# A new order for roundings, seeds and sums on ScalarE and VectorE around three borders between stages

### What is the reference?

```python
# attention in chunks of 64 tokens, 4 batches, 8 heads, 576 tokens, 64 columns per head
scores = scale * q_c @ k_c.T
attn = softmax(scores)                      # over the 64 keys of the chunk
x = (attn @ v_c), laid out as (2304, 512)
# gated product, 512 -> 1536 -> 512
x = ((x @ w_a) * (x @ w_b)) @ w_out
# four experts, 512 -> 1024 -> 512
p = domain_probs / domain_probs.sum(-1)
out = sum over e of p[:, e] * (relu(x @ w1[e]) @ w2[e])
```

### Which lines change?

Three places are touched, and in each the same instructions run in another order. In the third stage of the first third, `g` blocks 9 and 10 are rounded on ScalarE ahead of the sums of the last `w_out` unit; on VectorE the rest of block 9 is made ahead of these sums, and that of block 10 between them and their rests. In the last half expert of the first third (w = 7), ScalarE seeds bank C before it saves `t` and rounds the second half of `w2`, and rounds `XA12` after the first hidden block; VectorE makes the sums `XS3` and `XS2` after the hidden blocks C11, C22 and C21 and no longer between the halves of `w2`. At the border to the last third, ScalarE rounds `XS4` after the two seeds of bank B of the first pair, and no longer before them.

```diff
--- before.py
+++ after.py
@@ -1225,6 +1225,8 @@
                     else:
                         act.wait_ge(evac, evac_no(T - 1, PH - 1, "a7"))
                     seed_b(Q, s)
+                if T > 1 and j == 0:
+                    round_sum(T, XS4)
                 next_ab(1)
                 next_ab(2)
                 for s in range(2):
@@ -1409,13 +1411,15 @@
                     split_w2(w, 0)
                 else:
                     round_x2(1)
-                for s in range(2):
-                    act.wait_ge(c2_set, 4 * (Q - 1) + 3 + s)
-                    save_t(Q, s)
-                if w:
-                    split_w2(w, 1)
-                if w == PH - 1:
-                    round_sum(1, XA12)
+                def save_ts():
+                    for s in range(2):
+                        act.wait_ge(c2_set, 4 * (Q - 1) + 3 + s)
+                        save_t(Q, s)
+
+                if w < PH - 1:
+                    save_ts()
+                    if w:
+                        split_w2(w, 1)
                 for s in range(2):
                     if w:
                         act.wait_ge(added, TILES * (w - 1) + 5 + s)
@@ -1425,9 +1429,14 @@
                     seed_c(Q, s)
                 if w == 0:
                     round_x2(2)
+                if w == PH - 1:
+                    save_ts()
+                    split_w2(w, 1)
                 for s in range(2):
                     act.wait_ge(p2_made, 2 * Q + s + 1)
                     hi_h("C11", s, ps[:, BA[s], 0:N])
+                if w == PH - 1:
+                    round_sum(1, XA12)
                 for s in range(2):
                     act.wait_ge(c2_set, 4 * Q + s + 1)
                     hi_h("C22", s, c2[:, s, 0, :])
@@ -1535,7 +1544,6 @@
                     act.wait_ge(hw_lo, 7 * V + 7)
                     round_sum(T + 1, XS2)
                     round_sum(T + 1, XS1)
-                    round_sum(T + 1, XS4)
 
             act.wait_ge(warm_set, 1)
             act.activation(scrap[:, :], warm[:, 0:1], ACT.Copy)
@@ -1609,10 +1617,11 @@
                     round_wo(9)
                     round_g(8)
                     round_wo(10)
+                    round_g(9)
+                    round_g(10)
                     round_wo_sums(2)
                     round_wo(11)
-                    for i in range(9, FA):
-                        round_g(i)
+                    round_g(11)
                     for n in range(3):
                         split_w1(0, n)
                     act.wait_ge(x2_made, 1)
@@ -2027,8 +2036,6 @@
                         sum_x(1, XS1)
                         low_sum(1, XA11)
                         split_w2(w, 0)
-                        sum_x(1, XS3)
-                        sum_x(1, XS2)
                         split_w2(w, 1)
                     else:
                         split_w2(w, 0)
@@ -2045,6 +2052,8 @@
                 low_h(w, "C21", 0, c2[:, 0, 1, :])
                 low_h(w, "C21", 1, c2[:, 1, 1, :])
                 if last:
+                    sum_x(1, XS3)
+                    sum_x(1, XS2)
                     low_sum(1, XA12)
                     sum_x(1, XS4)
                 low_h(w, "C12", 0, ps[:, BB[0], 0:N])
@@ -2340,11 +2349,12 @@
                     low_wo(9)
                     low_g(8)
                     low_wo(10)
+                    low_g(9)
                     sum_wo(2)
+                    low_g(10)
                     low_wo_sums(2)
                     low_wo(11)
-                    for i in range(9, FA):
-                        low_g(i)
+                    low_g(11)
                     for n in range(3):
                         split_w1(0, n)
                     low_x2(0, A11, xr(0))
```

### What does the profiler show before the change?

One profiled execution on the slowest core, in us unless ns is written; L12 is line 12 of the kernel. 1 busy time (PEld: TensorE's weight loads), 2 busy tenths in 40 slices (PEclk: granted clock), 3 DMA queues, 4 the chain that ended last, 5 costly groups with the idle time before them and its releaser, 6 DMA issues.

```text
span 1190.8 us, 18862 instructions
## 1 busy us (share of the span) xinstructions
PE 1172.9 (98%) x7648; PEld 1131.8 (95%) x7648; DVE 860.6 (72%) x1148; ACT 502.0 (42%) x868; POOL 0.7 (0%) x6
## 2 busy tenths in 40 slices
PE   8999999999999999999999999999999999999997
PEld 7999988899999889999999999999999999999997
DVE  5786879887878883367877777797346677777787
ACT  6555454455445552235444344344233533333332
POOL 0000000000000000000000000000000000000000
PEclk9999999999999999999999999999999999999999
DMA  7296784898777699838777777648894877676761
GB/s 268 95 360 236 283 324 180 319 345 339 301 297 277 261 408 359 316 132 328 299 270 266 279 281 260 244 162 279 254 362 167 339 264 264 248 263 250 263 239 54
DMA packets 73163, 319.56 MB, mean 268 GB/s; under 512 B 7340, under 2 KB 13812, under 8 KB 56692
## 3 DMA queue, kind: packets, MB, share of 16 engines
q1 hardware_dynamic: 73076, 318.35, 72.4%
HBM read 221.81 MB, written 96.51 MB: 267 GB/s over the span
## 4 chain that ended last, share of the span: by engine, by line
PE 88%; DVE 5%; DMA 3%; ACT 2%; issue 1%; SPq 1%; DVEq 0%; ACTq 0%
PE ps L670 29%; PE ps L672 28%; PE ps L671 28%; DMA kept_w<-w 1%; DMA kept_wo<-wo_lone 1%; PE ps L680 1%; PE ps L699 1%; PE ps L707 1%; PE ps L688 1%; DMA kept_w<-lone 1%; DVE wo_three L1640 0%; ACT wo_three L1100 0%; PE ps L743 0%; DVE x L1640 0%; SPq L453 0%
## 5 line engine op out<-in xcount | busy, mean ns | idle before, releaser
L670 PE MATMUL ps<-x,wab 128*128 128x384 f32 x504 | 169.3, 336 | 0.6 <-ACT ps L1100 0.5
L672 PE MATMUL ps<-x,wab 128*128 128x384 f32 x504 | 168.4, 334 | 0.0
L671 PE MATMUL ps<-x,wab 128*128 128x384 f32 x504 | 168.4, 334 | 0.0
L1100 ACT ACTIVATE hw<-xraw 128x768 fp32r<-128x768 f32 x112 | 94.9, 847 | 163.3 <-DVE xraw L2116 80.7
L1100 ACT ACTIVATE ps<-ps 128x384 f32<-128x384 f32 (+1 forms) x184 | 91.5, 502 | 162.8 <-PE ps L672 159.9
L670 PE MATMUL ps<-hw,w2s 128*128 128x384 f32 x448 | 151.6, 338 | 0.0
L670 PE MATMUL ps<-x,w1s 128*128 128x384 f32 x448 | 151.5, 338 | 0.0
L672 PE MATMUL ps<-x,w1s 128*128 128x384 f32 x448 | 149.8, 334 | 0.0
L672 PE MATMUL ps<-hw,w2s 128*128 128x384 f32 x448 | 149.8, 334 | 0.0
L671 PE MATMUL ps<-hw,w2s 128*128 128x384 f32 x448 | 149.7, 334 | 0.0
L671 PE MATMUL ps<-x,w1s 128*128 128x384 f32 x448 | 149.7, 334 | 0.0
(11 more groups left out here) (198 smaller groups left out, 2262.8 us busy)
## 6 DMA issues: line engine op xcount, KB each, us to landing
wab<-kept_ab SPq DMA_DIRECT2D x70, 512.0 KB, 4.7
w1s<-kept_w SPq DMA_DIRECT2D x32, 1024.0 KB, 6.3
w2s<-kept_w SPq DMA_DIRECT2D x16, 2048.0 KB, 7.5
w1s<-kept_w SPq DMA_DIRECT2D x16, 1536.0 KB, 6.1
w2s<-kept_w SPq DMA_DIRECT2D x16, 1536.0 KB, 6.3
kept_ab<-wab SPq DMA_DIRECT2D x42, 512.0 KB, 5.4
raw<-in_w SPq DMA_DIRECT2D x16, 1024.0 KB, 10.6
kept_w<-w SPq DMA_DIRECT2D x16, 1024.0 KB, 13.0
```

Source lines behind the costliest of these rows:

```text
L670: pe.matmul(dst, stat(HI), mov(HI), start=first, stop=False, skip_group_check=True)
L671: pe.matmul(dst, stat(HI), mov(LO), start=False, stop=False, skip_group_check=True)
L672: return pe.matmul(dst, stat(LO), mov(HI), start=False, stop=last, skip_group_check=True)
L1100: return act.activation(dst, src, ACT.Copy)
```

### How long did it take before?

| What | Value |
|---|---|
| Median of three runs | 1194.07 us (1192.29 to 1195.15) |
| The profiled execution, its span | 1192.56 us, 1190.8 us |
| Busy: TensorE matmul, VectorE, ScalarE | 1172.9, 860.6, 502.0 us |
| TensorE's longest wait on VectorE's rest of `gs` | 2.7 us |
| TensorE's waits on ScalarE's seeds | 1.8 us in two, the longer 1.3 us at 413.10 |
| Matmul row of 128x384, mean | 334 to 338 ns |

### Faster or slower?

About level: a run takes 0.42% less time than it did.

The changed kernel takes 1189.09 us (median of seven runs, 1187.54 to 1191.28), the kernel before in the same session 1195.15 us (seven runs, 1192.29 to 1198.47). The ratio is 0.9958, with a 95% interval of 0.994 to 0.9976: of 1194.07 us that is 5.0 us less, between 2.9 and 7.2 us. The two medians lie 6.1 us apart; the ratio is not their quotient, which is 0.9949 and lies inside the interval. A gain given in us behind a ratio is the one by the ratio. The forecast was 1189.2 us.

What follows compares the result with a forecast made beforehand. TensorE was taken to bound the kernel, busy 1172.9 of 1190.8 us. The terms 2.4 + 1.9 + 0.6 = 4.9 us take 1194.1 to 1189.2 us, with a range of 1186.8 to 1191.8 us.

Steps and rivals of the forecast that it cites:

- The third stage, forecast 2.4 us: Third stage: the 2.70 us wait before block 9 of g goes; the write to the store's buffer limits the gain to 2.4 us.
- the 4.4 us of the forecast: Third stage: TensorE gets 4.4 us earlier to its end, by the 2.70 us wait and 1.7 us of clock fall.
- the clock's term: Third stage, after the old wait: clock at 0.94 then 0.72 over two stretches of 5 us, costing 1.7 us.
- a case beside it: Third stage: if the new S2 wait of about 2 us drops the clock, 1.7 us are lost again, giving 1190.9 us.
- The last half expert, forecast 1.9 us: Last half expert: two 0.96 us sums leave VectorE's path ahead of the hidden blocks; TensorE comes 1.9 us earlier.
- The last border, forecast 0.6 us: Last border: the 0.52 us wait for the seed goes, with a little of the refill behind it, 0.6 us.
- The strongest way to the other side: XS3 and XS2, behind the hidden blocks, hold up C12 and the output sums; with a clock fall at S2, 1195 us.

### Why was the prediction right in its sum, and where a term was off?

The main cause of the outcome: the kernel is bound by TensorE, and the change took waits for ScalarE and VectorE out of its list which no other wait replaced in full. In the profiled executions three stretches of TensorE's list became 2.84 us (third stage), 1.69 us (last half expert) and 0.79 us (last border) shorter, 5.3 us together; the rest of the list is as long as before, but for the opening, where nothing was changed. The measured ratio of 0.9958 (0.994 to 0.9976) is about 5.0 us, and the forecast sum was 4.9 us. That these two agree to 0.1 us is luck: the interval is 4.3 us wide, and the medians lie 6.1 us apart. The steady part is about 2.5 us: with the third stage put back into its old order, and only the last half expert and the last border changed, the ratio was 0.9978 (0.9962 to 0.9994), 2.6 us (medians of 1190.44 and 1192.23 us), and the traces give 2.4 us. The other part is the third stage's, about 2.4 us as the difference of the two ratios, give or take 2.9 us, and it is not a fixed size.

**The third stage, forecast 2.4 us: the mechanism was right, the size was counted as a fixed one and isn't.** The forecast said that the wait of 2.70 us for block 9 of `g` goes, that 4.4 us are free with the fall of the clock behind it, and that a new wait of about 2 us for S2 (a sum of blocks, operand of the first product of the experts) takes part of them back, because VectorE may not write the source of S2 before the stores of the sums have landed, and can write it 2.5 us earlier at most. All of this is there. The old wait is in no execution with the new order. The new one was 1.67 us with the whole change and 2.21 us with the third stage changed alone, with VectorE idle for 0.82 and 0.84 us ahead of that write for the last store. In the profiled executions of before and after the write came 2.84 us earlier, counted from the start of the stretch, and the stretch became 2.84 us shorter. A second dependence, which the forecast had missed, stands ahead of it: the split of the first half of `w2` waits for older stores of `w_out`, 0.76 us on ScalarE. With both dependences taken away, that split laid later and nothing else but the third stage changed, the kernel took 1188.57 us against 1192.23 us (ratio 0.9966, 4.1 us, between 2.4 and 5.8), and TensorE had no wait left there. So some 4 us are freed, near the 4.4 us of the forecast. Of the 1.69 us by which the same edit brings the source of S2 forward in the changed kernel, 0.82 us are the wait for the last store; how the other 0.87 us divide between the split's wait for stores and its own work was not tested.

On this the Trainium skill, "DMA: Bandwidth & Descriptors", section "Why a DMA increments its semaphore by 16 and not by 1", says that only the full count of a transfer's semaphore means that all of its data has landed. The trace agrees in kind: the store of the lone sum was issued at 165.53 us and took 10.7 us, and VectorE's write came 0.1 us behind its landing.

**The step that failed is the clock's term.** The forecast took the fall of the clock behind the old wait (1.7 us) as a fixed cost that the change removes, and left a fall behind the new wait out of its sum, as a case beside it. Both are matters of the single execution. Behind the old wait of 2.60 to 3.03 us the clock stayed at 1.00 once, fell to 0.94 and 0.72 over two stretches of 5 us once, and to 0.79 and 0.53 twice; the stretch from the last unit made part by part to the first scores of the experts took 143.21, 144.46, 145.78 and 145.97 us in these four. Behind the new wait of 1.67 us it stayed at 1.00 (the same stretch took 141.62 us), and behind that of 2.21 us it fell to 0.66 (143.73 us). Without any fall the third stage gives 143.21 - 141.62 = 1.6 us; with falls on either side one execution can gain 4.4 us or lose 0.5 us.

The mean granted clock of all executions shows what this comes to. With the new order and its wait in place it was 0.9960, both in seven executions of the whole change and in ten of the third stage changed alone. With the two dependences taken away as well it was 0.9974 (ten) and 0.9977 (twelve). With everything in the old order it was 0.9970 (19) and 0.9968 (23). A mean clock lower by 0.001 is 1.2 us of 1190 us, so by estimate the falls behind the new wait cost 1.7 to 2.0 us on average, and those behind the old wait 0.5 to 1.1 us. Each of these has an uncertainty of about 1 us, and they hold only if the other falls, such as the one in the opening, are equally frequent on both sides. The forecast's sum had 0 and 1.7 us. That is the likely reason, though not shown by itself, why the third stage alone measured no gain, 1193.44 against 1192.30 us, ratio 1.0004 (0.9987 to 1.0021), at most 1.5 us. The third stage of the whole change runs the same instructions, and the difference of the ratios gives it 2.4 us; the profiled executions have a mean of 144.9 us for the old order (four) and 142.7 us for the new (two), 2.2 us. With uncertainties this wide its share of the 5 us stays open.

The Trainium skill, "TensorE: Matmul & The Clock Gate", Part 1, says that the window in which activity is watched runs freely and that the same kernel therefore spends a different number of matmuls at the half clock from run to run. The traces agree that it varies: among executions that run the same instructions up to there, the wait of 2.90 us had no fall behind it, and the shorter one of 2.60 us had one as deep as that of 3.03 us.

**The last half expert, forecast 1.9 us, measured 1.7 us.** The forecast gave as the reason that two sums of 0.96 us leave VectorE's path ahead of the hidden blocks, for the last of which TensorE waited 1.55 us, and added that TensorE comes earlier also since its wait for the seed goes. The first is the whole of it, as far as one profiled execution each shows. With VectorE's part alone, the stretch around this place took 235.15 us against 236.85 us before, the same as with the whole change (235.16 us), though the wait for the seed was still there with 1.43 us. With ScalarE's part alone, the first output matmul came no earlier (62.16 us after the mark, 62.08 us before): the wait for the seed of 1.28 us became one of 1.57 us for VectorE 24 matmuls later. That the moved sums would not hold up the next hidden block, C12, was right: TensorE had no wait behind the one for the last of the others.

**The last border, forecast 0.6 us, measured 0.8 us.** The wait of 0.52 us for the seed went, with what followed it. The stretch to the end was 425.83 us before and 425.04 us after, 425.09 us with the third stage in its old order, and 425.8 us wherever this border was not changed.

**The strongest way to the other side**, at 1195 us, was that the moved sums hold up C12 and that the clock falls behind the wait for S2. The second half did happen, in the profiled execution with the third stage alone; the first half did not.

### What carries over to other kernels?

In a kernel that one engine bounds, a wait that goes is worth its length only if no other wait stands behind it: follow the shifted work on until it meets something that the change does not move, such as a landing store that guards a buffer, and count from there. Where the bound engine waits twice in a row and the later wait ends on a second engine's list, shorten that list, for the earlier wait alone gives nothing. A term that rests on the granted clock behind one wait needs more than one profile before it goes into a sum.

### What did the runs show of the hardware that I had not expected?

- The cost behind nearly the same wait differs from execution to execution. After TensorE had stood for 2.90 us its clock stayed at 2.4 GHz; after 2.60 us it was granted 0.79 and 0.53 of it over two stretches of 5 us. The stretch around it took 143.21, 144.46, 145.78 and 145.97 us in four executions of the same order.
- A wait of 2.5 us in the opening, put down to "issue", comes and goes between executions of the same order. With it the granted clock between 20 and 30 us is 0.83, without it 1.00, and the mark at 44 us comes 4 us later (48.27 against 44.23 us). These 4 us are more than the 2.8 us between the shortest and the longest run of the old third stage.
